# Fewer, wider idle products at the start, and attention steps of the first batches in earlier slots

**Trace summary.** How to read it: one execution, slowest core, us unless ns; L and a number is a source line. 1 busy time by engine, 2 the same in 40 slices (tenths; PEclk the granted TensorE clock), 3 DMA queues, 4 the chain that set the end, 5 groups by cost and what they waited for, 6 DMA issues and landing times.

```text
span 1644.5 us, 24580 instructions
## 1 busy us (share of the span) xinstructions
PE 1615.6 (98%) x9526; PEld 1496.7 (91%) x9526; DVE 1016.6 (62%) x1888; ACT 695.1 (42%) x1481; POOL 47.4 (3%) x81
## 2 busy tenths in 40 slices
PE   9999989999999999999999999999999999999999
PEld 6899888999999999999988888888888888899998
DVE  4777679867798768877544464446444644464443
ACT  4566567555675557645422242214211421142122
POOL 0000000100000000020000000000000000000000
PEclk9999999999999999999999999999999999999999
DMA  7333225433333424344364426442645254434541
GB/s 258 104 113 119 88 74 168 154 114 95 124 93 124 139 65 148 109 156 149 115 222 159 155 92 222 146 170 92 205 155 178 93 190 169 163 108 136 178 135 46
DMA packets 100755, 227.05 MB, mean 138 GB/s; under 512 B 9744, under 2 KB 43552, under 8 KB 100640
## 3 DMA queue, kind: packets, MB, share of 16 engines
q1 hardware_dynamic: 92160, 194.02, 36.3%
q0 software_dynamic: 8480, 31.47, 5.0%
HBM read 184.56 MB, written 40.89 MB: 137 GB/s over the span
## 4 chain that ended last, share of the span: by engine, by line
PE 82%; DVE 12%; ACT 3%; issue 2%; DMA 0%; ACTq 0%; DVEq 0%
PE acc L875 9%; PE acc L669 8%; PE acc L667 8%; PE acc L668 8%; PE side L667 7%; PE h L667 7%; PE h L669 7%; PE h L668 7%; PE side L669 7%; PE side L668 7%; PE acc L879 5%; DVE piece L1295 3%; DVE mixed L1295 2%; DVE floats L1480 2%; ACT floats L990 1%
## 5 line engine op out<-in xcount | busy, mean ns | idle before, releaser
L875 PE MATMUL acc<-g,w 128*128 128x288 f32 x1792 | 272.3, 294 | 0.0
L875 PEld LDWEIGHTS acc<-g,w 128*128 128x128 f32 x1792 | 249.0, 188 | 0.0
L990 ACT ACTIVATE g<-floats 128x288 fp32r<-128x288 f32 x256 | 113.8, 444 | 227.6 <-DVE floats L1480 140.5
L1295 DVE TENSOR_TENSOR g<-floats,g 128x288 fp32r<-128x288 f32 x256 | 115.2, 450 | 76.8 <-ACT g L990 75.4
L667 PE MATMUL h<-attn,mixed 128*128 128x288 f32 x512 | 157.6, 308 | 3.9 <-DVE floats L1480 2.0
L1480 DVE SCALAR_TENSOR_TENSOR floats<-floats,h 128x288 f32<-128x288 f32 x256 | 130.5, 510 | 45.2 <-ACT floats L1149 43.5
L879 PE MATMUL acc<-g,w 128*128 128x288 f32 x896 | 156.1, 296 | 0.2 <-DVE g L1295 0.2
L669 PE MATMUL h<-attn,mixed 128*128 128x288 f32 x512 | 151.1, 295 | 0.0
L668 PE MATMUL h<-attn,mixed 128*128 128x288 f32 x512 | 151.0, 295 | 0.0
L1295 DVE TENSOR_TENSOR piece<-floats,piece 128x512 fp32r<-128x512 f32 (+3 forms) x203 | 135.8, 689 | 23.7 <-ACT piece L990 21.6
L1295 DVE TENSOR_TENSOR u<-sums,u 128x462 fp32r<-128x462 f32 (+1 forms) x120 | 76.8, 640 | 92.6 <-ACT u L990 92.6
(11 more groups left out here) (257 smaller groups left out, 3695.6 us busy)
## 6 DMA issues: line engine op xcount, KB each, us to landing
ring<-w_scratch SPq DMA_DIRECT2D x90, 512.0 KB, 5.7
ring_c<-w_scratch SPq DMA_DIRECT2D x60, 512.0 KB, 4.9
w_scratch<-piece POOLq DMA_DIRECT2D x36, 512.0 KB, 4.1
floats<-w_in SPq DMA_DIRECT2D x64, 256.0 KB, 3.2
ring_b<-w_scratch SPq DMA_DIRECT2D x30, 512.0 KB, 7.0
y_scratch<-floats POOLq DMA_DIRECT2D x16, 576.0 KB, 3.6
floats<-kT SPq DMA_DIRECT2D x28, 288.0 KB, 3.0
floats<-qT SPq DMA_DIRECT2D x28, 288.0 KB, 2.9
```

The costliest lines, as they stand in the source:

```text
L875: pe.matmul(acc[:, m, 0:CH], w2[:, j, x, m * P:(m + 1) * P], g[:, s % 2, 0, :], start=False, stop=False)
L990: return nc.scalar.activation(dst, src, ACT.Copy, **kw)
L1295: return nc.vector.tensor_tensor(dst, x, high.bitcast(F32), ALU.subtract)
```

**Timings so far.**

| | us |
|---|---|
| median of three runs | 1646.36 (1645.92 to 1646.6) |
| the profiled execution, its own time | 1646.35 |
| its span in the profile | 1644.5 |
| TensorE busy (PE) | 1615.6 (98%) |
| VectorE busy (DVE) | 1016.6 (62%) |
| ScalarE busy (ACT) | 695.1 (42%) |
| GpSimd busy (POOL) | 47.4 (3%) |

**Reference program.**

```python
def sm_attn(qq, kk, vv):                       # per batch (8) and head (8)
    s = scale * (qq @ kk.T)                    # scale = 64 ** -0.5
    a = exp(s - max(s)); a = a / (sum(a) + 1e-9)
    return a @ vv
p_packed = sm_attn(p, k, v)                    # p: 32 x 64, k and v: 576 x 64
x = sm_attn(q, p_packed, p_packed)             # q: 576 x 64 -> tokens 4608 x 512
h = x @ w_in                                   # 512 x 2048
x = (maximum(h, 0) + alpha * minimum(h, 0)) @ w_out
g, val = x @ w_gate, x @ w_val                 # 512 x 1536 each
out = (g * sigmoid(g) * val) @ w_down
```

**Modification.** The idle products become 8 of 512 columns in place of 24 of 64, and the zeroed stretch of g grows with them. The mixes of batch 0 move from slots 1, 2, 4, 6 to 0 to 3; the second attention of batch 0, chunk 1, from 7 to 4; the first attention of batch 1 from 8 to 5, with its turn one slot later in relation; the steps after it up to slot 54 by one to three slots; the mixes of pair 1 start in slot 56 and no longer in 58. Two normalizations come nine slots behind their scores and no longer three.

```diff
--- before.py
+++ after.py
@@ -24,7 +24,7 @@
 EPS = 1e-9
 
 NCH = 2 * B
-WARM = 24
+WARM = 8
 SLOTS = NCH * NT1
 RING = 4
 PW = 2 * SEQ
@@ -87,42 +87,40 @@
     FRONT[s + ST + 1].append(("packedT", b))
 
 
-def _second_attention(b, c, at):
+def _second_attention(b, c, at, norm=3):
     FRONT[at].append(("scores2", b, c))
     BACK[at].append(("turn2", b, c))
     BACK[at + 1].append(("max2", b, c))
     MID[at + 2].append(("exp2", b, c))
     BACK[at + 2].append(("sum2", b, c))
-    BACK[at + 3].append(("norm2", b, c))
-
-
-for _n, _slots in ((2, (1, 2)), (3, (4, 6))):
+    BACK[at + norm].append(("norm2", b, c))
+
+
+for _n in range(2, 4):
     for _half in range(2):
-        FRONT[_slots[_half]].append(("mixA", 0, _n, _half))
-        OUT[_slots[_half]].append(("mixAout", 0, _n, _half))
-_second_attention(0, 1, 7)
-BACK[12].append(("attn", 0, 1))
-_first_attention(1, 8)
-_second_attention(1, 0, 21)
-BACK[27].append(("attn", 1, 0))
+        FRONT[2 * _n - 4 + _half].append(("mixA", 0, _n, _half))
+        OUT[2 * _n - 4 + _half].append(("mixAout", 0, _n, _half))
+_second_attention(0, 1, 4)
+BACK[9].append(("attn", 0, 1))
+_first_attention(1, 5, 7)
+_second_attention(1, 0, 19)
+BACK[24].append(("attn", 1, 0))
 for _n in range(4):
     for _half in range(2):
-        FRONT[23 + 2 * _n + _half].append(("mixA", 1, _n, _half))
-        OUT[23 + 2 * _n + _half].append(("mixAout", 1, _n, _half))
-_first_attention(2, 31)
-_second_attention(1, 1, 33)
-BACK[41].append(("attn", 1, 1))
-_first_attention(3, 44, 7)
-_second_attention(2, 0, 46)
-_second_attention(2, 1, 49)
-BACK[54].append(("attn", 2, 0))
+        FRONT[21 + 2 * _n + _half].append(("mixA", 1, _n, _half))
+        OUT[21 + 2 * _n + _half].append(("mixAout", 1, _n, _half))
+_first_attention(2, 29)
+_second_attention(1, 1, 31, 9)
+BACK[42].append(("attn", 1, 1))
+_first_attention(3, 42, 7)
+_second_attention(2, 0, 44)
+_second_attention(2, 1, 47, 9)
+BACK[51].append(("attn", 2, 0))
 for _p in range(1, B // 2):
     _s = 64 * _p
     for _n in range(4):
         for _q in range(KD):
-            _at = _s - 8 + 4 * _n + _q + (1 if _p == 1 else 0)
-            if (_p, _n) == (1, 0):
-                _at = (58, 58, 59, 60)[_q]
+            _at = _s - 8 + 4 * _n + _q
             FRONT[_at].append(("mix", _p, _n, _q))
             OUT[_at].append(("mixout", "mix", _p, _n, _q))
     BACK[_s + 1].append(("attn", 2 * _p, 1))
@@ -192,7 +190,7 @@
     MID[_j - 3].append(("split", ("o", _j)))
 for _b in range(1, B):
     _s = [s for s in range(SLOTS) if ("scores1", _b, 0) in FRONT[s]][0]
-    MID[_s - 8].append(("load_p", _b))
+    MID[max(0, _s - 8)].append(("load_p", _b))
     MID[_s - 2].insert(0, ("split_p", _b))
 
 
@@ -730,7 +728,7 @@
             def warm():
                 once.wait_ge(idle_zeroed, 1)
                 for n in range(WARM):
-                    pe.matmul(hb[1][:, 0:64], g_[:, 0:P], g_[:, P:P + 64], start=True, stop=True)
+                    pe.matmul(hb[1][:, :], g_[:, 0:P], g_[:, P:P + 512], start=True, stop=True)
 
             def scores1(e):
                 _, b, half = e
@@ -1563,7 +1561,7 @@
                     nc.vector.tensor_copy(ostage[:, m, 0:HALF[r]], bank_groups[(r + 1 + half) % 2][m][:, 0:HALF[r]]
                                           ).then_inc(out_copied[m], 1)
 
-            nc.vector.memset(g_[:, 0:P + 64].bitcast(F32), 0.0).then_inc(idle_zeroed, 1)
+            nc.vector.memset(g_[:, 0:P + 512].bitcast(F32), 0.0).then_inc(idle_zeroed, 1)
             for e in PLAN:
                 if e[0] == "m1":
                     max1_0(e[1])
```

**Predicted.** TensorE, busy 98% of the span, was taken to bound the kernel. From 1646.4 us, 0.8 for the start and 2 for the slots came off and 0.4 lost early was added: 1644.0 us, between 1639.0 and 1648.5.

**Effect.** The edit hardly moved the run time (-0.17%).

| | before | after |
|---|---|---|
| median of 17 runs each, us | 1646.13 (1645.28 to 1646.77) | 1643.28 (1642.22 to 1644.8) |
| ratio, with its 95% interval | | 0.9983 [0.9977, 0.9989] |
| span of the profiled execution, us | 1644.5 | 1641.5 |

The kernel became faster by 2.85 us. The page of the kernel after still shows TensorE at 98%; it lists busy us, share and instructions.

The account below looks back on a forecast made before the run.

Parts of the forecast that it names:

- its base of 1646.4 us: Whole kernel: the time before the change, from which the forecast subtracted its gains to reach 1644.0 us.
- the outcome that was given the highest chance: Whole kernel: a time within 0.2% of the kernel before, chance 0.52; faster had 0.34, slower 0.14.
- It can only win idle time of TensorE: Stretches to 300 us: no product of the real work is removed, so only TensorE's idle time there can be won.
- 17.0 us as the ceiling: Stretches to 300 us: TensorE's idle 4.02, 2.34, 5.22 and 5.41 us together, the most the change could win.
- The start, counted at 0.8 us: Kernel start: shorter idle products, despite a larger zeroing, let the first scores begin near 5.1 to 5.5 us; 0.8 us won.
- limited by k: Kernel start: the first scores, beginning near 5.1 to 5.5 us, would be held back by k.
- The estimate of at most 3.4 us for the eight wide products: Kernel start: eight idle products of 512 columns, at the column cost the slow first scores suggest, take at most 3.4 us.
- The slots, counted at 1.6 us net: Slots to 300 us: 2 of 10.6 us idle at 130 to 300 us won, 0.4 us lost early.
- later norms and a later turn: Stretch of 130 to 300 us: a later norm and turn should remove part of the short waits for VectorE.
- The way to slower that was feared: First ten slots become bound by VectorE beside the w_out splits; half a microsecond each gives 1650.6 us; slower had 0.14.

**Why the prediction was right in sign and near in size, and where its steps missed.**

The main cause of the 2.85 us: the first attention starts and runs earlier behind 8 idle products of 512 columns. That part alone, on the kernel before, took 1644.12 us against 1645.9, and its trace keeps a lead of 2.2 us through the slots. The rest comes from the last mix of the second pair of batches (a mix is a product of packed values with w_in), which moved from slot 72 to 71 and no longer waits behind VectorE's sums of weights. In the traced spans the rest is 0.7 us (1641.5 us against 1642.2 us with the wide idle products alone), in the medians of all spans 0.8 us; by time the intervals of the two ratios overlap (0.9983 [0.9977, 0.9989] and 0.999 [0.9981, 0.9999]).

- **Forecast 1644.0 us, measured 1643.28.** Inside the range; 2.4 us below its base of 1646.4 us were forecast and 2.85 us came, and the change stayed within 0.2%, the outcome that was given the highest chance. The split between the parts was wrong: 0.8 us for the start and 1.6 us for the slots, where the traces show 2.05 us and 0.95 us of 3.0 us. The two misses have opposite signs and partly cancel, so that the sum came out this close is in part luck.
- **"It can only win idle time of TensorE", with 17.0 us as the ceiling: the premise that failed.** TensorE was idle 28.9 us of the span before and 28.6 us after; it was busy 1615.6 us and then 1612.9 us. Nearly all of the gain is busy time: 3.58 us and not 5.14 us from the first idle product to the first scores, and 5.20 us and not 6.19 us from the first scores to the end of the second ones.
- **The start, counted at 0.8 us: the mis-sized term.** Its first half held: the first scores were put at 5.1 to 5.5 us and began at 5.17 us, not at 6.26. They were thought to be limited by k; no wait for k shows in front of them, not even where they began at 4.81 us, behind 15 idle products of 64 columns. The estimate of at most 3.4 us for the eight wide products does not follow from the scores that it names: 4.19 us for 8 x 288 columns is 1.8 ns a column, which makes 7.4 us of 4096 columns; measured were the 3.58 us. What was missed is the rate. The prediction saw that the first scores ran slowly and carried that slowness over unchanged. But the stretch at half rate, 687 ns a product in place of 406, ended near 8 us and not near 10.8.
- **Earlier end or width?** The kernel after with 15 idle products of 64 columns, which end as early as the 8 wide ones, again stayed at half rate to about 10.6 us, and its traced span was 1.2 us longer. So in the traces 0.8 us of the start comes from the earlier end and 1.2 us from the width. But this was the longest of its ten executions: the medians of the spans, 1641.9 and 1641.5 us, and of the times, 1643.67 and 1643.28 us, are only 0.4 us apart, within the noise. By time the earlier end carries most of the start, and the worth of the width is not shown.
- The Trainium skill ("TensorE: Matmul & The Clock Gate", Part 1, What's actually happening) says that the half rate is the default state, that activity releases it, and that the moment varies between runs. The traces agree: every one began at half rate, and with the same wide products the rise came anywhere from 5.8 to 8 us. They show besides that a row of TensorE without a gap did not bring an early rise by itself: behind narrow products without a gap it came at 10.5 to 12 us.
- **The slots, counted at 1.6 us net, through later norms and a later turn.** Right that short waits for VectorE would go, wrong about which. The gain sits in slots 72 and 74: waits of 1.30 and 0.52 us for VectorE's splits vanish. A mix waits for the split of the mix two before it; the last one needed that of slot 70, which stands behind the sums of the weights, and now needs that of slot 69. Elsewhere the waits only changed places: 1.18 and 1.43 us in slots 58 and 59 before, 1.18 and 1.41 us in slots 56 and 61 after. With the mixes put back and all attention steps left moved, the waits of slots 72 and 74 returned (1.22 and 0.52 us) and the time was 1645.97 us. Of that, 1.7 us is a fall of the clock behind a wait of 2.23 us; without it the span is 1642.0 us, no better than with the wide idle products alone beyond the 0.2 us by which its start was ahead. So the later norms and the later turn, moved with the other steps, won nothing by themselves.
- **What the moved attention steps are for.** A mix of the second pair needs the packed values of batch 3, whose last step stood in slot 57 and now stands in 55. Only so can the mixes begin in slot 56, one in each slot, and end one slot earlier. Moved earlier without that, they double up in slot 60 as well as in 58; the kernel before with that alone took 1649.19 us.
- **The way to slower that was feared**, VectorE binding the first ten slots, did not happen. Where the work done so far is the same again, in slot 11, the kernel after is 2.45 us ahead, more than the 2.05 us of its start.

Open: how much of the time, and not only of the traced span, belongs to the width. Open too: in four of the 17 executions of the kernel after, and in two of the eleven with the wide idle products alone, the mean clock is 0.999 and the span 1641.6 to 1644.3 us, while it is 1.000 in all 48 executions of the kernel before that have a clock on record. So the change seems to bring a fall of the clock in some executions; no trace shows where.

**What to carry to other kernels.**

Look at the length of single products at the start of a kernel: if the same product is about 1.7 times longer than later on (here 687 and 406 ns), the idle products ahead of it are worth ending when the first operands are ready, down to the point where the next transfer (here v) bounds. Wider ones are worth a try; here they ended the slow stretch earlier in the traces, with 0.4 us in the medians, within the noise. In a schedule by slots, first find the burst on the helper engine (here the sums in slot 70) and move steps that wait for that engine clear of it; one slot was worth more than any looser spread. Be wary of two such steps in one slot where TensorE is otherwise full: behind waits of about 2 us the clock fell here in most executions, and that cost almost as much again. The kernel before had such a double slot too, with waits of 1.18 and 1.43 us, and its clock did not fall, so look at the clock of every execution and not of one.

**What the runs showed of the hardware.**

- Narrow idle products kept TensorE's row at full busy share, and the products behind them still ran at half rate for long: behind 15 or 24 products of 64 columns, 0.21 us apart, the half rate lasted until 10.5 to 12 us in three traces; behind 8 of 512 columns, 0.45 us apart, it ended between 5.8 and 8 us in four.
- The clock can fall in the middle of a busy kernel. In the two traces where it did, TensorE had just waited 1.42, 0.73 and 1.78 us within 12 us, or 2.23 us at once, and it ran at 1.2 GHz for about 3.4 us (1.7 us lost). In a third trace with waits of 1.42, 0.73 and 1.77 us it did not fall. It varies between executions of one kernel: with the mixes of the second pair one slot earlier on the kernel before, nine of eleven had a mean clock of 0.999 and spans of 1646.9 to 1647.7 us, and two had 1.000 and 1644.7 and 1644.8 us.
- The clock column read 1.00 at the start of every trace, where the products' lengths show half rate.
